# Splitting the experts' weights one stage later

**Trace summary.** How to read it: one execution, slowest core, us unless ns; L and a number is a source line. 1 busy time by engine, 2 the same in 40 slices (tenths; PEclk the granted TensorE clock), 3 DMA queues, 4 the chain that set the end, 5 groups by cost and what they waited for, 6 DMA issues and landing times. The chain is left out here.

```text
span 2343.5 us, 34690 instructions
## 1 busy us (share of the span) xinstructions
PE 1933.7 (83%) x9566; PEld 1587.5 (68%) x9566; DVE 1328.8 (57%) x3603; ACT 967.6 (41%) x2168; POOL 748.9 (32%) x710
## 2 busy tenths in 40 slices
PE   6476877677767767199999999998759999999985
PEld 4473557554757666177777777777648888888875
DVE  2496858886425444356666565665655555555542
ACT  3362333233212222044555454554325555555553
POOL 2143204340145565402322232223203333333332
PEclk9788998999757777599999999999979999999998
DMA  6656876696746665355555555556456666666674
GB/s 202 189 154 224 276 199 163 191 301 201 220 140 229 208 210 174 128 195 197 196 184 200 195 188 179 183 199 227 170 188 223 218 220 219 220 220 222 221 255 157
DMA packets 165096, 473.72 MB, mean 202 GB/s; under 512 B 23875, under 2 KB 82543, under 8 KB 134856
## 3 DMA queue, kind: packets, MB, share of 16 engines
q1 hardware_dynamic: 130280, 387.73, 50.2%
q0 software_dynamic: 23168, 61.15, 7.5%
q10 hardware_dynamic: 11552, 23.69, 3.3%
HBM read 367.71 MB, written 107.63 MB: 203 GB/s over the span
## 5 line engine op out<-in xcount | busy, mean ns | idle before, releaser
L1190 DVE SCALAR_TENSOR_TENSOR m_hid<-m_pH,m_hid 128x512 fp32r<-128x512 f32 (+1 forms) x848 | 545.9, 645 | 378.5 <-ACT m_hid L1141 316.8
L1141 ACT ACTIVATE m_hid<-m_pH 128x512 fp32r<-128x512 f32 (+1 forms) x848 | 477.5, 564 | 623.2 <-PE m_pH L1068 601.0
L1066 PE MATMUL m_pH<-m_xT,m_w 128*128 128x512 f32 (+1 forms) x848 | 355.3, 419 | 33.3 <-DVE m_hid L1190 19.5
L1260 POOL DMA_INDIRECT rows<-m_rows,m_idx x194 | 190.6, 982 | 522.3 <-DVEq L1227 468.7
L1080 PE MATMUL m_pO<-m_hid,m_w 128*128 128x512 f32 (+1 forms) x848 | 319.7, 377 | 22.7 <-DMA m_w<-halves_next_w 13.4
L1264 POOL DMA_INDIRECT out_dram<-m_rows,m_token x194 | 190.3, 981 | 427.7 <-ACT m_rows L1155 382.6
L1068 PE MATMUL m_pH<-m_xT,m_w 128*128 128x512 f32 (+1 forms) x848 | 318.9, 376 | 0.0
L1067 PE MATMUL m_pH<-m_xT,m_w 128*128 128x512 f32 (+1 forms) x848 | 318.4, 376 | 0.0
L1082 PE MATMUL m_pO<-m_hid,m_w 128*128 128x512 f32 (+1 forms) x848 | 317.2, 374 | 0.0
L1081 PE MATMUL m_pO<-m_hid,m_w 128*128 128x512 f32 (+1 forms) x848 | 316.2, 373 | 0.0
L952 POOL DMA_INDIRECT rows<-oi_rows,oi_idx x192 | 194.0, 1011 | 204.7 <-DVEq L850 98.0
(11 more groups left out here) (190 smaller groups left out, 2583.0 us busy)
## 6 DMA issues: line engine op xcount, KB each, us to landing
m_w<-halves_w SPq DMA_DIRECT2D x106, 1024.0 KB
m_w<-halves_next_w SPq DMA_DIRECT2D x106, 1024.0 KB
pr_mats<-in_inner_dram SPq DMA_DIRECT2D x92, 256.0 KB, 4.3
inner_back<-pr_c SPq DMA_DIRECT2D x92, 256.0 KB, 4.1
oi_C<-inner_back SPq DMA_DIRECT2D x32, 728.0 KB
m_x<-rows SPq DMA_DIRECT2D x88, 264.0 KB, 4.4
halves_w<-pr_parts POOLq DMA_DIRECT2D x16, 1024.0 KB
halves_next_w<-oi_parts ACTq DMA_DIRECT2D x32, 512.0 KB
```

The source lines that it names most:

```text
L1066: nc.tensor.matmul(out, high, xT[:, s % 2, 0, 0:w], start=True, stop=False)
L1141: nc.scalar.activation(hid[:, s % 2, c, 0, 0:w], pH[:, c % 2, 0:w], ACT.Relu).then_inc(H_high, 1)
L1190: nc.vector.scalar_tensor_tensor(hid[:, s % 2, c, 1, 0:w], pH[:, c % 2, 0:w], 0.0, hid[:, s % 2, c, 0, 0:w].bitcast(F32), ALU.max, ALU.sub ...
L1260: pool.indirect_dma_start(next_rows, bass.IndirectOffsetOnAxis(r.idx[:, s, t:t + 1], 0), rows[:, s, t, LEAD:LEAD + ROW], None, bounds_chec ...
```

**Old kernel.**

- time, median of 3: 2351.18 us (2349.52 to 2354.03)
- profiled execution: 2345.24 us, span 2343.5 us
- busy share: TensorE 83%, VectorE 57%, ScalarE 41%, GpSimd 32%
- moved: 473.72 MB, mean 202 GB/s

**Reference program.**

```python
h_filt = (np.maximum(pos_emb @ w1, 0.0) @ w2) * window          # S = 11456, D = 128
y = irfft(rfft(x * v, 2 * S) * rfft(h_filt, 2 * S))[:S]          # for each of B = 2
x = (x * y).reshape(B * S, D)                                    # N = 22912 tokens
for layer in (moe, moe2):                                        # E = 8 experts, F = 1024
    logits = x @ w_gate (+ modality_bias[modality_id] in the first)
    e_idx, gate = argmax(logits), softmax(logits)[argmax]
    x[e_idx == e] = gate * (np.maximum(x[e_idx == e] @ w1[e], 0.0) @ w2[e])
```

**Patch.** GpSimd has no work in the product stages any more. The inverse stage splits the first layer's weights, again 16 times 128x1024. The second layer's weights are split within m1, in 33 pieces of 128x512 (the last is padding): three tiles of every four big ones carry one piece, loaded and stored by SyncE's queue (256 KB in, 512 KB out), its high part made by ScalarE after hidden chunk 6, its low part by VectorE after hidden chunk 0 of its next turn. The weights come in one array of pieces, laid out on the host, and the expert layers load two runs of 4 KB for each partition of a matrix where they loaded one of 8 KB.

```diff
@@ constants
+PIECE = F // 2
+PIECES = 4 * E + 1
+PER_TURN = 3
@@ products
-def products(nc, half, A, mats_d, c_d, weights, halves_d):
+def products(nc, half, A, mats_d, c_d):
...
-        raw = sb("raw", [128, 2, F])
-        parts = sb("parts", [128, 2, 2, F], F32R)
...
-        @block.gpsimd
-        def _(pool):
-            split_weights(nc, pool, sem, weights, halves_d, raw, parts)
@@ inverse_stage, SyncE and ScalarE
                 for layer in range(2):
-                    src = weights[layer](i // 2, s)
-                    dst = raw[:, s, layer] if layer == 0 else raw[:, s, layer].rearrange("p (c d) -> p c d", d=D)
-                    sp.dma_start(dst, src).then_inc(w_in[s], 16)
+                    sp.dma_start(raw[:, s, layer], weights[layer * GROUPS + i]).then_inc(w_in[s], 16)
...
                 for layer in range(2):
-                    dst = halves_d[layer].rearrange("e p h (a f) -> e p h a f", a=2)
-                    act.dma_start(dst[i // 2, :, :, i % 2], parts[:, i % 2, :, layer].bitcast(F32)
+                    act.dma_start(halves_d[layer * GROUPS + i], parts[:, i % 2, :, layer].bitcast(F32)
                                   ).then_inc(w_out[i % 2], 16)
@@ experts
-        w1s = sb("w1", [D, 2, 2, F], F32R)
-        w2s = sb("w2", [128, 2, 2, F], F32R)
+        w1s = sb("w1", [D, 2, 2, 2, PIECE], F32R)
+        w2s = sb("w2", [128, 2, 2, 2, PIECE], F32R)
+        w_of = w_d[0:4 * E].rearrange("(l e a) p h f -> l e p a h f", l=2, a=2)
...
+            raw = sb("raw", [128, PER_TURN, PIECE])
+            parts = sb("parts", [128, PER_TURN, 2, PIECE], F32R)
...
+        def later(k, s):
+
+            return s < PER_TURN and not (isinstance(k, int) and k >= BIG)
...
-                sp.dma_start(w1s[:, s % 2].bitcast(F32), w1_d[bass.ds(e, 1)].rearrange("a p h f -> p (a h) f")
+                sp.dma_start(w1s[:, s % 2].bitcast(F32), w_of[0, bass.ds(e, 1)].rearrange("x p a h f -> (x p) a h f")
                              ).then_inc(w1_in[s % 2], 16)
...
+            def load_later(k, s, turn):
+                if later(k, s):
+                    sp.wait_ge(later_low, PER_TURN * turn + (s + 1))
+                    sp.dma_start(raw[:, s], later_d[bass.ds(turn * PER_TURN + s, 1)].rearrange("x p f -> (x p) f")
+                                 ).then_inc(raw_in[s], 16)
+
+            def store_later(k, s, turn):
+                if later(k, s):
+                    sp.wait_ge(later_low, PER_TURN * turn + (s + 1 + PER_TURN))
+                    sp.dma_start(next_w_d[bass.ds(turn * PER_TURN + s, 1)].rearrange("x p h f -> (x p) h f"),
+                                 parts[:, s].bitcast(F32)).then_inc(parts_out[s], 16)
...
+            if then:
+                sp.sem_inc(parts_free, PER_TURN)
+                stages += [(load_later, 0), (store_later, 3), (settle_later, 4)]
...
+            def later_highs(k, s, turn):
+                if later(k, s):
+                    act.wait_ge(raw_in[s], 16 * turn + 16)
+                    act.wait_ge(parts_free, PER_TURN * turn + (s + 1))
+                    nc.scalar.activation(parts[:, s, 0], raw[:, s], ACT.Copy).then_inc(later_high, 1)
...
+                if then and c == 6:
+                    stages.append((later_highs, 0))
...
+            def later_lows(k, s, turn):
+                if later(k, s):
+                    dve.wait_ge(later_high, PER_TURN * turn + (s + 1))
+                    nc.vector.tensor_tensor(parts[:, s, 1], raw[:, s], parts[:, s, 0].bitcast(F32),
+                                            ALU.subtract).then_inc(later_low, 1)
...
+                if then and c == 0:
+                    stages.append((later_lows, 1))
@@ program
-                products(nc, half, A, a["inner"], c_d, weights[half:half + 1], halves[half:half + 1])
+                products(nc, half, A, a["inner"], c_d)
...
-                      [half_by_row(a["moe2_w1"]), half_by_chunk(a["moe2_w2"])], halves[2:])
-        experts(nc, "m1", rows1_d, table1, consts, halves[0], halves[1], None,
-                then=(a["moe2_w_gate"], a["route"], rows2_d, table2))
-        experts(nc, "m2", rows2_d, table2, consts, halves[2], halves[3], a["out"])
+                      a["moe_w"], halves)
+        experts(nc, "m1", rows1_d, table1, consts, halves, None,
+                then=(a["moe2_w_gate"], a["route"], rows2_d, table2, a["moe2_w"], next_halves))
+        experts(nc, "m2", rows2_d, table2, consts, next_halves, a["out"])
```

More of the change, by code:

```diff
@@ L37 @@
 COLS = 12
-assert BIG % 4 == 0 and 2 * BIG + SMALL == BLOCKS and COLS % 4 == 0 and E * CAP < NOWHERE
+PIECE = F // 2
+PIECES = 4 * E + 1
+PER_TURN = 3
+assert BIG % 4 == 0 and 2 * BIG + SMALL == BLOCKS and COLS % 4 == 0 and BIG // 4 * PER_TURN == PIECES and E * CAP < NOWHERE
 def makers(nc, ctx, stage):
@@ L650, in pad @@
         sp.wait_ge(self.emptied, 16 * (E + 1))
[L653 to L680, removed]
 def inverse_stage(nc, xT_d, c_d, mr_d, w_gate, bias, mods_d, numbers_d, route_d, consts, rows_d, table, weights,
@@ L964, in _, with experts @@
                     settle(i - 1)
-def experts(nc, name, rows_d, table, consts, w1_d, w2_d, out_d, then=None):
+def experts(nc, name, rows_d, table, consts, w_d, out_d, then=None):
     with ExitStack() as ctx:
@@ L995, in experts @@
         if then:
-            w_gate, route_d, next_rows, next_table = then
+            w_gate, route_d, next_rows, next_table, later_d, next_w_d = then
             n = SUB
@@ L1003, in experts @@
             filled, chain_t = sem("filled"), sem("chain_t")
+            raw = sb("raw", [128, PER_TURN, PIECE])
+            parts = sb("parts", [128, PER_TURN, 2, PIECE], F32R)
+            raw_in, parts_out = ([sem(f"{n}{s}") for s in range(PER_TURN)] for n in ("raw_in", "parts_out"))
+            parts_free, later_high, later_low = sem("parts_free"), sem("later_high"), sem("later_low")
         padding, wiped = sem("padding"), sem("wiped")
@@ L1040, in load_w2, with settle_later @@
                 sp.wait_ge(O_copied, k + 1)
-                sp.dma_start(w2s[:, s % 2].bitcast(F32), w2_d[bass.ds(e, 1)].rearrange("a p h f -> p (a h) f")
+                sp.dma_start(w2s[:, s % 2].bitcast(F32), w_of[1, bass.ds(e, 1)].rearrange("x p a h f -> (x p) a h f")
                              ).then_inc(w2_in[s % 2], 16)
-            pipeline(sp, TILES, 4, [(load_x, 0), (load_w1, 0), (load_w2, 1)], BIG)
+            def load_later(k, s, turn):
[8 more added lines that the diff above has]
+                                 parts[:, s].bitcast(F32)).then_inc(parts_out[s], 16)
+            def settle_later(k, s, turn):
+                if later(k, s):
+                    sp.wait_ge(parts_out[s], 16 * turn + 16)
+                    sp.sem_inc(parts_free, 1)
+            stages = [(load_x, 0), (load_w1, 0), (load_w2, 1)]
+            if then:
+                sp.sem_inc(parts_free, PER_TURN)
+                stages += [(load_later, 0), (store_later, 3), (settle_later, 4)]
+            pipeline(sp, TILES, 4, stages, BIG)
             if then:
@@ L1062, in step @@
                     pe.wait_ge(H_low, k * FC + (c + 1))
-                    high, low = (w1s[:, s % 2, h, c * 128:(c + 1) * 128] for h in range(2))
+                    high, low = (w1s[:, s % 2, c // 4, h, c % 4 * 128:(c % 4 + 1) * 128] for h in range(2))
                     w = subs(k) * 128
@@ L1076, in step @@
                     pe.wait_ge(H_low, k * FC + (c + 3))
-                    high, low = (w2s[:, s % 2, h, c * 128:(c + 1) * 128] for h in range(2))
+                    high, low = (w2s[:, s % 2, c // 4, h, c % 4 * 128:(c % 4 + 1) * 128] for h in range(2))
                     w = subs(k) * 128
@@ L1173, in _ @@
             if then:
+                dve.sem_inc(later_low, PER_TURN)
                 dve.sem_inc(P_read, 1)
@@ L1286, in program @@
     rows1_d, rows2_d = (dram(f"rows{i}", (E * CAP + TILE, ROW)) for i in (1, 2))
-    halves = [dram(f"halves_{name}", (E, 128, 2, F)) for name in ("w1", "w2", "next_w1", "next_w2")]
-    weights = [by_row(a["moe_w1"]), by_chunk(a["moe_w2"])]
+    halves, next_halves = (dram(f"halves{i}", (PIECES, 128, 2, PIECE)) for i in (1, 2))
     with ExitStack() as ctx:
@@ L1394, in laid_out @@
     out["moe_modality_id"] = by_chunk_of_tokens(padded(kinds)[:, at.transpose(1, 2, 0), 0])
+    for name in ("moe", "moe2"):
+        one = out.pop(f"{name}_w1").reshape(E, D, 2, PIECE).swapaxes(1, 2)
+        two = out.pop(f"{name}_w2").reshape(E, 2, FC // 2, 128, D).swapaxes(2, 3)
+        pieces = [one.reshape(2 * E, 128, PIECE), two.reshape(2 * E, 128, PIECE)]
+        out[f"{name}_w"] = np.concatenate(pieces + [np.zeros((1, 128, PIECE), np.float32)])
     return out
```

**Effect.** Change in run time: +1.6%.

| | before | after |
|---|---|---|
| time, median of 10 | 2354.85 us (2349.52 to 2383.67) | 2401.04 us (2384.69 to 2403.62) |
| ratio to before | | 1.016 (95%: 1.0122 to 1.0197) |
| profiled execution | 2345.24 us, span 2343.5 us | 2398.96 us, span 2397.2 us |

What follows compares the result with a forecast made beforehand. Neither changed place was held to be limited by bytes alone: VectorE, held up by GpSimd, bound the products, and TensorE was nearly always busy in the first expert layer. 2351 - 42 + 13 = 2322 us, range 2303 to 2339.

Steps and rivals of the forecast that it cites:

- The product stages: Both product halves: without GpSimd's splitting beside VectorE's combining, 54 us at most, less 12 us: minus 42 us.
- 2.42 us a step: Product stages: pace of eight matmul records without splitting, giving 52 us instead of 80 and 69 instead of 95.
- 12 us that no row gave: Product stages: taken off the gain for filling each pipeline and TensorE's lower clock at the start, which stay.
- 305 ns for the combining operation alone: Product stages: VectorE's second combining operation, 128x256, as a quarter of 1221 ns for 128x1024; beside GpSimd it took 876.
- The routing stage: Inverse and routing: as many bytes split as before, other weights, in longer contiguous runs: 0.
- The first expert layer: First expert layer: 33 added pieces, 0.2 to 0.6 us each reaching TensorE, 33 times 0.4: plus 13 us; extra DMA fits.
- The strongest way to the other side: Products give only 20 us, pieces cost 1.13 us each, some weight loads late, 45 us: 2376 us; slower given 0.04.

Runs made afterwards that it cites:

- the six experiments: Six edits of the changed kernel: piece used later, piece loaded earlier, wait alone, wait and copy, GpSimd's splitting back, GpSimd's arithmetic alone; ratios 0.9839 to 1.0407.

**Why the prediction was wrong.**

It said 2322 us, 29 us faster; the kernel took 2401 us against 2355, 46 us slower.

**The product stages, forecast at minus 42 us.** The size came out: from 305.1 to 264.3 us, minus 41. With GpSimd's splitting put back alone they took 306.0 us. The mechanism was half right. It was put down above all to GpSimd holding up VectorE's combining operations. In the trace before they show it (start us, us, engine):

```profile
209.73 1.60 DVE L396 TENSOR_TENSOR pr_P<-pr_prod 128x256 f32<-128x256 f32 x1
209.99 1.05 POOL L669 CAST pr_parts<-pr_raw 128x1024 fp32r<-128x1024 f32 x1
...
211.13 2.40 POOL L671 TENSOR_TENSOR pr_parts<-pr_raw,pr_parts 128x1024 fp32r<-128x1024 f32 x1
211.25 2.56 DVE L398 TENSOR_TENSOR pr_P<-pr_prod 128x256 f32<-128x256 f32 x1
```

Both combining operations last until about 0.3 us after the GpSimd operation beside them has ended, 1.60 and 2.56 us instead of 0.42. The Trainium skill, page "SBUF — State Buffer", section "Who interferes with whom", says that a VectorE instruction with two SBUF inputs contends with a GpSimd instruction that reads SBUF, one with at most one SBUF input does not, and the ports that the two engines share are an exclusive lock. The lengths here agree, and so does the product operation, which has one of its inputs in PSUM and stays at 686 ns with and without GpSimd. But GpSimd's arithmetic without its transfers cost the stages only 16.7 of the 41 us; whether the rest is the transfers themselves or the longer time over which the arithmetic spreads with them is open.

That the sum hit 41 is in part luck. It took 2.42 us a step, half 0's pace once the splitting had ended, for both halves, where half 1's own stretch gave 2.57 (140 matmul records in 45 us), and took off 12 us that no row gave. The halves gave 25.2 and 15.6 us, where 28 and 26 less 12 stood in the sum. It also took 305 ns for the combining operation alone, a quarter of the time of one four times as wide; without GpSimd it measured 417.

**The routing stage, forecast at 0.** It took 412 us in the profiled execution after, 400 before. In the six experiments, whose stage is the same code, it took 401 to 418 us (401.0 with GpSimd's arithmetic alone, 417.8 with its splitting back). So 12 us is no more than it varies by. Its length goes with TensorE's granted clock: at 0.68 or 0.69 it took 400 to 404 us (before, and two of the experiments), at 0.65 to 0.67 it took 412 to 418 (after, and the other four). Whether the change had a part in that clock stays open.

**The first expert layer, forecast at plus 13 us.** This step failed, and it alone turns the sign: the layer went from 724.5 to 796.5 us, plus 72. The prediction priced what the pieces add (0.61 and 0.52 us of work, 0.75 MB of transfers) and held the transfers to be free because the DMA share had room. The work measured 0.68 and 0.63 us, and the room was there. What it did not ask is when a piece lands and who stands still until then. SyncE issues the load behind that of the tile's second weight matrix, whose semaphore wait is passed late, in the tile read 9.0 us behind the first matrix; the piece lands 5.0 us after its issue, and ScalarE reaches its copy some 2.4 us before that, 73.6 us in 31 waits. ScalarE works in order, so hidden chunk 7 waits with it, then VectorE's low part, then the row fields that VectorE writes behind it, then GpSimd, for which VectorE waits at that point of every tile (2.6 us each, before and after), then the next tile's first chunk, then TensorE.

The main cause of the slowdown is this late load. With the load issued before that of the second matrix and nothing else changed, the layer took 728.4 us instead of 796.5 and the kernel 2328 us, a ratio of 0.984 to the kernel before. With its use moved one tile later instead, 731.0 us and 2327 us. In both, the added operations and transfers are all there, and they cost 4 to 6.5 us, no more than this layer's time varies by (796.5, 802.4 and 790.0 us in three kernels with the same code there), and less than forecast. The time of either lies in the range of the prediction, 2303 to 2339 us, but not because its terms were right: with the earlier load the routing stage took 413.2 us and the second expert layer 632.5, 13 and 7 us more than before where it had nothing, and the filter and the spectra differ by some 6 us between single executions.

Why a wait of 73.6 us costs nearly its whole length is shown in part. The first expert layer as a window, before; after; with each piece only loaded and waited for, neither split nor stored; and with ScalarE's copy of the piece kept as well, but still no subtraction and no store. The columns are the stretch in us, its length, the busy time of TensorE, its weight loads, VectorE, ScalarE and GpSimd with their instructions in brackets, TensorE's granted clock, the DMA share and GB/s:

```profile
994.00:1717.00 723.00, 662.54 (x3336) 535.78 (x3334) 438.57 (x1843) 343.64 (x777) 192.41 (x195) 0.97 0.55 192
```

```profile
965.00:1760.00 795.00, 683.85 (x3336) 552.49 (x3334) 456.37 (x1876) 358.33 (x810) 201.98 (x195) 0.95 0.60 207
```

```profile
961.00:1708.00 747.00, 657.62 (x3336) 538.96 (x3334) 439.01 (x1843) 343.23 (x777) 190.54 (x195) 0.97 0.55 197
```

```profile
971.00:1729.00 758.00, 659.62 (x3336) 541.49 (x3334) 438.66 (x1843) 360.27 (x810) 190.91 (x195) 0.97 0.55 194
```

TensorE's pauses (length less busy time) are 60 us before and 111, 89 and 98 us in the others. So of the 72 us, 51 are pauses and 21 are the same 3336 matmuls taking longer. ScalarE waited 56.9 us in the third and 54.4 us in the fourth window, and the pauses grew by 29 and 38 us: a part of each delay was absorbed. A model in which a fixed 1.2 us of each delay is absorbed and the rest paid in full asked for 768 us or more in the fourth and failed, at 759.4.

The 21 us go with the clock. In one tile TensorE paused for 1.84 us until 1202.43, and behind the pause its granted clock is 0.50, 1.2 GHz instead of 2.4:

```profile
1203.00:1206.00 3.00, 3.00 (x8) 2.32 (x8) 2.14 (x10) 0.60 (x1) 1.80 (x2) 0.50 0.14 45
```

By the trace's clock records the changed kernel's layer has 16 such stretches of half clock, 15 of them right behind a pause of 1.8 to 2.0 us; the layer before had 3. Not every pause brings one: in the fourth window there were 28 pauses over 1.5 us and 6 such stretches, in the changed kernel 33 and 16. Why its clock falls so much oftener is not shown.

**The strongest way to the other side** named late weight loads in a few words, without asking which load or why, beside product stages that would give 20 us and pieces that would cost all of their 1.13 us of work. It came to 2376 us; the product stages gave 41 and the work cost about 0.2 us a piece or less, so only the late loads of it came true, and dearer than it had them.

**The second expert layer** was forecast unchanged, in that no term stood for it: 625.7 us before, 636.5 after, 628.6 to 635.8 in the six experiments. In this stage TensorE's waits for a weight matrix went from 37.0 us (20 of them) to 42.7 us (21). The last tiles wait for each matrix; three of those waits in a row on the chain that ended last before, and three of those after (start us, us):

```profile
2266.04 4.81 DMA m_w<-halves_next_w
...
2274.76 5.17 DMA m_w<-halves_next_w
...
2283.37 4.97 DMA m_w<-halves_next_w
```

```profile
2320.90 5.48 DMA m_w<-halves
...
2340.34 5.33 DMA m_w<-halves
...
2350.37 5.61 DMA m_w<-halves
```

The first three have a mean of 4.98 us, the others 5.47. The others near the end are alike, 4.93 to 5.05 before and 5.16 to 5.56 after. The matrices now come in two runs of 4 KB a partition instead of one of 8 KB. That fits, and was not tried alone.

**What to carry to other kernels.**

When work with its own load is put into a busy in-order engine, find in the trace the moment at which that engine reaches it, and the moment at which the load can be issued: all semaphore waits ahead of it in the issuing engine's program count. Room in the DMA share says nothing about that. Here one line, the load placed before an unrelated wait, was worth 68 us of the first expert layer, and the operations, added where everything had landed, cost almost nothing (about 0.2 us a piece or less, for 1.3 us of work).

**What the runs showed of the hardware that was not expected.**

- Two costs that were small alone were large together: 24 us for the wait, 6.5 us for the work, 72 us for both. 21 of the 72 us are matmuls at a lower granted clock, which neither brought alone: TensorE was busy 683.85 us in the changed kernel's layer, 657.62 with the wait alone and 662.54 before.
- In the stretch from 1020 to 1600 us the DMA share went up from 0.60 to 0.69 when the load stood ahead of the second matrix and the wait was gone, and the layer became faster by 68 us. With the piece used one tile later instead, its load of 256 KB took 6.0 us to land instead of 5.0, and nothing waited for it.
- VectorE's subtraction of 128x512 took 681 ns and ScalarE's copy 632, where half of the routing stage's 128x1024 operations (1221 and 1048 ns) would be 611 and 524: a narrower operation is dearer by the element.
- GpSimd's arithmetic alone lengthened the two product stages by 16.7 us, its arithmetic with transfers by 41.7.
